# GpSimd takes operand sums, high halves, weight splits and output squares of layer one

### Which function is being tuned?

```python
def _attn_ref(q, k, v, tau):                       # q, k, v: (1, 6016, 256)
    qn = q / (np.linalg.norm(q, axis=1, keepdims=True) + 1e-06)
    kn = k / (np.linalg.norm(k, axis=1, keepdims=True) + 1e-06)
    s = kn.transpose(0, 2, 1) @ qn / tau           # 256 x 256
    s = s - s.max(-1, keepdims=True)
    a = np.exp(s)
    a /= a.sum(-1, keepdims=True) + 1e-09
    return (v @ a)

def _moe_ref(x, w_in, w_out):                      # layer one, d_ff 2048
    h = x @ w_in
    g = np.where(h >= 1, h, np.where(h <= -1, 0.0, (h + 1) ** 2 / 4))
    return g @ w_out

def _moe2_ref(x, w_gate, w_val, w_out, rms_g):     # layer two, d_ff 1536
    rms = np.sqrt(np.mean(x * x, axis=-1, keepdims=True) + 1e-06)
    xn = x / rms * rms_g
    g = xn @ w_gate
    silu = g * (1.0 / (1.0 + np.exp(-g)))
    return (silu * (xn @ w_val) @ w_out)
```

### Which lines change?

GpSimd makes `xc_sum` for all tiles but the later ones of layer two, `xc_high` for the tiles after the first of layer one, `w1_high(1)` to `w1_high(7)`, the splits of `w_out` of layer one (high part alone for the first quarter), the squares of `y` with their sum for the tiles of layer one, the scale columns of each tile (`scale_s`), and a few high halves of layer two's weights. ScalarE and VectorE lose those instructions. The alternate operand buffers `xs` now hold all seven products instead of two. VectorE's remaining work for the next tile is spread over the pairs in another order, and `maximum(n1 - 1, 1)` stands ahead of the first `combine`. Two of the four late output pieces are issued after `p3` instead of before it. The first tile's scale comes from the sum of squares of `v` (ScalarE) in place of the largest absolute value (VectorE), and `w_out` of layer two is surveyed by squares on ScalarE in place of peaks on VectorE.

```diff
-PIECES1 = {"p6": 1, "p4": 3, "p5": 4}
+PIECES1 = {"p6": 1, "p4": 3, "p5": 2, "p3": 2}
...
-        xs_hi = at("xs_hi", XS, [P, 2, BANK], F16)
-        xs_lo = at("xs_lo", XS + 2048, [P, 2, BANK], F16)
+        xs_places = [(XS, i) for i in range(4)] + [(GA + 4096, i) for i in range(2)] + [(XC + 22528, 0)]
...
+            def xc_sum(X, i):
+                n = half(X % WT)
+                if X == 0:
+                    pool.wait_ge(v0_copied, 2 if i else 1)
+                elif X < WT:
+                    pool.wait_ge(vT_ready, 4 * X)
+                else:
+                    pool.wait_ge(x_ready, 2 * CT * (X - WT + 1))
...
+            def xc_high(X, p):
+                n, slot = half(X), PRODUCTS[p][1]
+                pool.wait_ge(x_scale_ready, X + 1)
+                pool.wait_ge(xsum_ready, 4 * X + (1 if p in ("p1", "p2") else 3 if p == "p7" else 4))
+                if X >= 2:
+                    pool.wait_ge(made[p], groups_before(X - 1))
+                nc.gpsimd.tensor_scalar(xc_pair(X, p)[0][:, 0:n], xraw[:, slot, 0:n], column(X_SCALE, X), None,
+                                        ALU.mult).then_inc(xc_hi_ready, 1)
+
+            def scale_s(X):
+                pool.wait_ge(x_scale_ready, X + 1)
+                pool.wait_ge(w_scale_ready, 1)
+                a, both = column(X_SCALE, X), column(V_BOTH, X)
+                step(nc.gpsimd.tensor_scalar(both, column(UNIT, X), W_UNIT, None, ALU.mult))
+                nc.gpsimd.tensor_scalar(column(S_DOMAIN, X), a, W_SCALE, None, ALU.mult)
+                nc.gpsimd.tensor_scalar(column(S_HALF, X), a, W_SCALE, 0.5, ALU.mult, ALU.mult)
+                nc.gpsimd.tensor_scalar(column(S_ROOT, X), column(ROOT, X), W_ROOT, None, ALU.mult)
+                step(nc.gpsimd.tensor_scalar(column(Y_SCALE, X), both, 2.0 ** 19, 2.0 ** -15, ALU.mult, ALU.max))
+                nc.gpsimd.tensor_scalar(column(G_SCALE, X), both, 2.0 ** 15, 2.0 ** -19, ALU.mult,
+                                        ALU.min).then_inc(s_scale_ready, 1)
+                pool.wait_ge(o_scale_ready, 1)
+                nc.gpsimd.tensor_scalar(column(Y_SCALE, X), column(Y_SCALE, X), O_UNIT, None,
+                                        ALU.mult).then_inc(y_scale_ready, 1)
...
+            def w1_high(p):
+                pool.wait_ge(w_scale_ready, 1)
+                pool.wait_ge(w1sum_ready, w1_sums_until(p))
+                pool.wait_ge(w1_hi_ready, p + 1)
+                nc.gpsimd.tensor_scalar(w1c_hi[p][:], w1c_raw[p][:], W_SCALE, None, ALU.mult).then_inc(w1_hi_ready, 1)
+
+            def wo1_high():
+                pool.wait_ge(o_scale_ready, 1)
+                nc.gpsimd.tensor_scalar(wo1_hi[:, 0:4, :], wo1_raw[:, 0:4, :], O_SCALE, None,
+                                        ALU.mult).then_inc(wo1_hi_ready, 1)
+
+            def split_wo1(i):
+                rows = slice(4 * i, 4 * i + 4)
+                pool.wait_ge(o_scale_ready, 1)
+                step(nc.gpsimd.tensor_scalar(wo1_raw[:, rows, :], wo1_raw[:, rows, :], O_SCALE, None, ALU.mult))
+                step(nc.gpsimd.tensor_copy(wo1_hi[:, rows, :], wo1_raw[:, rows, :]))
+                pool.wait_ge(wo1_split, i)
+                for u in (rows.start, rows.start + 2):
+                    last = nc.gpsimd.tensor_tensor(wo1_lo[:, u:u + 2, :], wo1_raw[:, u:u + 2, :],
+                                                   wo1_hi[:, u:u + 2, :], ALU.subtract)
+                last.then_inc(wo1_split, 1)
+
+            def y_squares(i):
+                n, y = half(i // 2), y_sb[i % 2]
+                pool.wait_ge(y_copied, i + 1)
+                pool.wait_ge(y_stored[i % 2], 16 * (i // 2 + 1))
+                for a in range(CT):
+                    last = nc.gpsimd.tensor_tensor(y[:, a, 0:n], y[:, a, 0:n], y[:, a, 0:n], ALU.mult)
+                last.then_inc(ysq_ready, 1)
+                pool.wait_ge(ysq_ready, i + 1)
+                nc.gpsimd.tensor_tensor(y[:, 0, 0:n], y[:, 0, 0:n], y[:, 1, 0:n], ALU.add).then_inc(ysum_ready, 1)
...
+            def wc_high(j, part):
+                pool.wait_ge(wsum_ready, 4 * j + 4)
+                pool.wait_ge(made["p3"], N1 - PAIRS1 + 2 * j + 2)
+                pool.wait_ge(last_scale_ready, 1)
+                s = slice(0, 4) if part == 0 else slice(4, 7)
+                nc.gpsimd.tensor_scalar(wc_hi[j][:, s], wc_raw[j][:, s], C_SCALE, None,
+                                        ALU.mult).then_inc(wc_hi_ready, 1)
+
+            def wo2_high():
+                pool.wait_ge(wo2_loaded[0], 16)
+                pool.wait_ge(last_scale_ready, 1)
+                nc.gpsimd.tensor_scalar(wo2_hi[:, 0:4, :], wo2_raw[:, 0:4, :], O2_SCALE, None,
+                                        ALU.mult).then_inc(wo2_hi_ready, 1)
+
+            def wo2_lower(i):
                 pool.wait_ge(wo2_hi_ready, i + 1)
                 rows = slice(4 * i, 4 * i + 4)
                 nc.gpsimd.tensor_scalar(wo2_down[:, rows, :], wo2_hi[:, rows, :], 1.0 / SHIFT, None,
                                         ALU.mult).then_inc(wo2_down_ready, 1)
 
+            xc_sums(0)
+            w1_sums(1)
+            w1_high(1)
+            w1_sums(2)
+            w1_high(2)
+            w1_high(3)
+            wo1_high()
+            w1_sums(4)
+            split_wo1(1)
+            w1_high(4)
+            w1_sums(6)
+            xc_sums(1)
+            w1_high(5)
+            split_wo1(2)
+            w1_high(6)
+            for p in ("p1", "p2", "p7"):
+                xc_high(1, p)
+            scale_s(1)
+            split_wo1(3)
+            w1_high(7)
+            for p in ("p6", "p4", "p5", "p3"):
+                xc_high(1, p)
+            for T in range(1, WT - 1):
+                xc_sums(T + 1)
+                y_squares(2 * T - 2)
+                y_squares(2 * T - 1)
+                for p in ("p1", "p2"):
+                    xc_high(T + 1, p)
+                scale_s(T + 1)
+                for p in ORDER[2:]:
+                    xc_high(T + 1, p)
+            wc_high(0, 0)
+            wc_high(0, 1)
+            xc_sums(WT)
+            wo2_high()
+            wo2_lower(0)
+            wc_high(1, 0)
+            wc_high(1, 1)
+            wo2_lower(1)
+            wo2_lower(2)
...
                     relu(n1 - 1, 3)
+                    square(n1 - 1, 1)
+                if p == 1 and T:
+                    copy_y(T - 1, 1)
                 spare(s1, "p1", c11_ready, n1, n, n1 % 2, s1_ready)
-                if n1:
-                    square(n1 - 1, 1)
-                else:
+                if n1 == 0:
                     w1_copy_both(2)
-                    w1_high(1)
                 spare(s7, "p7", c22_ready, n1, n, 3, s7_ready)
                 spare(s2, "p6", c21_ready, n1, n, n1 % 2, s2_ready)
                 if n1 == 0:
-                    w1_high(2)
-                if n1 == 4:
-                    w1_high(6)
-                if n1 in (5, 6):
-                    xc_high(1, ("p1", "p2")[n1 - 5])
-                if last and p in (4, 6):
-                    wc_high(p // 2 - 2, 1)
-                if last and p == 5:
-                    wo2_high(0)
-                if into:
+                    wo1_squares(3)
+                if into and last:
                     xc_high(T + 1, "p7")
-                if p == 0 and T:
-                    xc_high(T, "p5")
-                if p == 1 and T:
-                    copy_y(T - 1, 1)
                 if n1:
                     g_high(n1 - 1, 1)
                 relu(n1, 0)
-                if p == 0 and T:
-                    xc_high(T, "p3")
                 square(n1, 0)
                 if n1 == 0:
                     w1_copy_both(4)
-                    wo1_high(0)
-                if n1 == 1:
-                    w1_high(3)
-                if n1 == 2:
-                    wo1_high(2)
-                if into:
+                if into and last:
                     xc_high(T + 1, "p6")
                 relu(n1, 2)
-                if n1 == 1:
-                    wo1_high(1)
-                if n1 in (2, 3):
-                    w1_high(n1 + 2)
-                if n1 == 5:
-                    w1_high(7)
-                if n1 == 6:
-                    wo1_high(3)
                 if p == 0 and T:
                     copy_y(T - 1, 0)
-                if 1 <= T < WT - 1:
-                    if p in (2, 3):
-                        y_squares(2 * T + p - 4)
-                    if T == WT - 2 and p == 4:
-                        root_mean_square(0)
-                if last:
-                    if p in (3, 5):
-                        wc_high(p // 2 - 1, 0)
-                if p == PAIRS1 - 2 and T:
+                if 1 <= T <= SURVEYS and p == 1:
+                    wo2_squares(T - 1)
+                if T == WT - 2 and p == 4:
+                    root_mean_square(0)
+                if last and p == PAIRS1 - 2:
                     xc_high(T + 1, "p1")
                 g_high(n1, 0)
```

(207 more changed lines are left out.)

168 lines of the change are left out of this document (76 added, 92 removed).

### What does the profiler show before the change?

One profiled execution on the slowest core, in us unless ns is written; L12 is line 12 of the kernel. 1 busy time (PEld: TensorE's weight loads), 2 busy tenths in 40 slices (PEclk: granted clock), 3 DMA queues, 4 the chain that ended last, 5 costly groups with the idle time before them and its releaser, 6 DMA issues.

```text
span 1083.6 us, 14659 instructions
## 1 busy us (share of the span) xinstructions
PE 1046.6 (97%) x4984; PEld 503.9 (47%) x4984; DVE 928.4 (86%) x1373; ACT 822.0 (76%) x1148; POOL 39.8 (4%) x43
## 2 busy tenths in 40 slices
PE   9989999999999999999999999999999999999998
PEld 8854344434434434444444444444444444444565
DVE  6988998998898998889999998887888788787765
ACT  6679898889889889989898767557657656656655
POOL 0360000000000000000011100000000000000000
PEclk9999999999999999999999999999999999999999
DMA  9911202201211201003214001102012011011012
GB/s 356 309 25 19 80 1 60 52 26 44 54 40 39 35 1 40 1 1 98 59 50 125 16 1 40 28 13 76 18 20 59 1 20 32 23 20 20 2 20 54
DMA packets 112698, 53.50 MB, mean 49 GB/s; under 512 B 85616, under 2 KB 100592, under 8 KB 112624
## 3 DMA queue, kind: packets, MB, share of 16 engines
q1 hardware_dynamic: 112480, 52.32, 17.3%
q10 hardware_dynamic: 144, 0.26, 0.1%
HBM read 40.24 MB, written 12.32 MB: 49 GB/s over the span
## 4 chain that ended last, share of the span: by engine, by line
PE 52%; DVE 23%; ACT 13%; issue 11%; POOL 0%; ACTq 0%; DVEq 0%; POOLq 0%
PE ps L1633 10%; PE ps L1635 10%; PE ps L1634 10%; PE ps L1676 4%; PE ps L1677 4%; PE ps L1675 4%; DVE h_sb L1006 4%; PE ps L1711 4%; ACT q_sb L653 3%; ACT q_sb L659 3%; DVE g_lo L1022 3%; DVE h_sb L1016 2%; ACT g_hi L588 2%; DVE h_sb L1012 2%; DVE h_sb L1013 2%
## 5 line engine op out<-in xcount | busy, mean ns | idle before, releaser
L588 ACT ACTIVATE s<-ps 128x512 f32<-128x512 f32 (+1 forms) x360 | 200.3, 583 | 20.6 <-PE ps L1635 19.3
L1633 PE MATMUL ps<-xc_hi,wc_hi 128*128 128x512 f16 (+1 forms) x504 | 188.9, 375 | 2.8 <-ACT s L588 1.6
L1635 PE MATMUL ps<-xc_hi,wc_lo 128*128 128x512 f16 (+1 forms) x504 | 188.8, 375 | 0.0
L1634 PE MATMUL ps<-xc_lo,wc_hi 128*128 128x512 f16 (+1 forms) x504 | 188.8, 375 | 0.0
L1653 PE MATMUL ps<-g_hi,wo_hi 128*128 128x512 f16 (+1 forms) x384 | 144.9, 377 | 20.1 <-DVE g_lo L1022 19.9
L588 ACT ACTIVATE h_hi<-cg 128x512 f16<-128x512 f32 (+1 forms) x144 | 88.8, 620 | 86.1 <-DVE cg L1128 75.2
L1654 PE MATMUL ps<-g_lo,wo_hi 128*128 128x512 f16 (+1 forms) x384 | 144.2, 376 | 0.0
L1655 PE MATMUL ps<-g_hi,wo_lo 128*128 128x512 f16 (+1 forms) x384 | 144.1, 375 | 0.0
L588 ACT ACTIVATE g_hi<-h_sb,sc 128x1024 f16<-128x1024 f32 (+1 forms) x96 | 108.3, 1128 | 44.8 <-DVE h_sb L1013 31.9
L1022 DVE SCALAR_TENSOR_TENSOR g_lo<-h_sb,sc,g_hi 128x1024 f16<-128x1024 f32 (+1 forms) x96 | 120.3, 1253 | 24.3 <-ACT g_hi L588 24.0
L1107 DVE SCALAR_TENSOR_TENSOR h_lo<-h_hi,cg 128x512 f16<-128x512 f16 (+1 forms) x144 | 97.4, 676 | 23.2 <-ACT h_hi L588 21.9
(11 more groups left out here) (176 smaller groups left out, 1573.9 us busy)
## 6 DMA issues: line engine op xcount, KB each, us to landing
y_scratch<-y_sb SPq DMA_DIRECT2D x10, 512.0 KB, 3.0
xraw<-y_scratch SPq DMA_DIRECT2D x10, 512.0 KB, 4.4
out_dram<-outT_sb SPq DMA_DIRECT2D x80, 64.0 KB, 1.9
vstage<-in_v_dram SPq DMA_DIRECT2D x64, 64.0 KB, 2.3
qk_sb<-in_q_dram SPq DMA_DIRECT2D x7, 512.0 KB, 12.5
qk_sb<-in_k_dram SPq DMA_DIRECT2D x7, 512.0 KB, 13.1
wo_raw<-in_moe_w_out_dram SPq DMA_DIRECT2D x7, 512.0 KB, 9.7
w_in_raw<-in_moe_w_in_dram SPq DMA_DIRECT2D x4, 512.0 KB, 9.8
```

The costliest lines, as they stand in the source:

```text
L588: return nc.scalar.activation(dst, src, ACT.Copy, **kw)
L1633: nc.tensor.matmul(dst, w_h, x_h, start=p in ("p1", "p2", "p7"), stop=False, skip_group_check=True)
L1634: nc.tensor.matmul(dst, w_h, x_l, start=False, stop=False, skip_group_check=True)
L1635: nc.tensor.matmul(dst, w_l, x_h, start=False, stop=True, skip_group_check=True).then_inc(made[p], 1)
```

### How fast was the old version?

| what | value |
|---|---|
| time, median of 3 runs | 1084.71 us (1084.62 to 1086.07) |
| profiled execution, its own time | 1085.74 us |
| its span | 1083.6 us |
| PE busy | 1046.6 us (97%) |
| DVE busy | 928.4 us (86%) |
| ACT busy | 822.0 us (76%) |
| POOL busy | 39.8 us (4%) |
| mean granted TensorE clock | 0.998 of full speed |
| 110 to 530 us (layer one), PE busy | 400.4 of 420 us |
| the same stretch, DVE and ACT busy | 379.8 and 370.3 us |
| 700 to 1000 us (layer two), PE busy | 299.7 of 300 us |
| 700 to 800 us: PE matmuls | 463 in 99.7 us busy |

### What was predicted before the run?

TensorE was taken to set the end, with layer two full and about 20 us of layer-one waits to be had; 17 back less 2 for the start gave 1084.7 - 15 = 1069.7, predicted 1070 us, range 1060 to 1081.

### What happened to the run time?

Slower: a run takes 2.2% more time than it did.

The changed kernel takes 1109.13 us, median of 4 runs (1108.45 to 1109.51), beside 1084.85 us for the kernel before: a ratio of 1.0221 with a 95% interval of 1.0203 to 1.0239, 24.3 us slower. The forecast was 1070 us.

What follows compares the result with a forecast made beforehand.

Steps and rivals of the forecast that it cites:

- The bound: Whole kernel: TensorE sets the end, layer two busy 299.7 of 300 us, layer one idle about 20 us in 420.
- I expect 17 back: Layer one: of about 20 us of TensorE waits to be had, 17 us return; 17.1 us is one wait for g's low half.
- The move of two pieces behind the last product: Each layer-one pair: six matmuls at 0.22 us put p3 about 1.3 us earlier against the late pieces; longest wait 1.0 us.
- GpSimd can hide its work in a tile: Layer one: GpSimd takes some 25 us of added work in an 80 us tile and can hide it; only the first is tight.
- the sum: Whole kernel: 17 us back less 2 for the start, 1084.7 - 15 = 1069.7 us.
- its worst case: GpSimd slower or slowing VectorE, low halves wait, first tile loses 10 us: 1092 us; slower had chance 0.06 overall.
- The relief of the two engines: Per layer-one tile of eight pairs: VectorE loses about 4 to 5 us, ScalarE 7 us; 0.5 and 0.9 us a pair.
- 2 us for the start: First tile: deduction because a first output weight half behind three weight halves can hold pair one by 2 to 4 us.

### Why was the prediction wrong?

**The main cause was not in the forecast at all.** It spoke of the work moved to GpSimd and of two late output pieces, and took the rest of the order of layer one as given. But the change, as its diff shows, also put ScalarE's late square (1.15 us) and, once a tile, a copy of `y` ahead of its spare copy of the first product, which takes that product out of its PSUM bank. TensorE's fourth product adds onto that bank, so it waits for the copy in nearly every pair. This move of ScalarE's work, made alone in the kernel before with no new work on GpSimd, gave 1112.03 us against 1084.67 us, and raised TensorE's wait for ScalarE's copies from 5.6 to 49.0 us. In the changed kernel, with the first high half of `w_out` given back to ScalarE, putting the whole old order back (ScalarE's, VectorE's and the places of the pieces) took 21.9 us off (1101.83 to 1079.91 us). ScalarE's part alone was not put back there.

**The bound was read rightly.** The forecast said that TensorE sets the end, that layer two is full, and that layer one loses 17.1 us of 420 in waits for VectorE's low half of `g`. Layer two stayed full (TensorE busy 299.5 of 300 us from 700 to 1000 us), and what layer one lost stayed in the time.

**The step that failed: "I expect 17 back", the whole wait for VectorE's low half of `g` counted as time gained.** That wait did fall, from 17.1 to 2.0 us in that stretch. But it counts the one operand that came last; it was taken as time that would be free once it was gone. The spare copy, another operand of the same loop, cost TensorE only 0.6 us in the whole of 110 to 560 us before. A list of waits does not show how much later that copy could have come, and the change used this slack up: from 110 to 530 us the new wait is 24.6 us. A shorter chain for one operand came with a longer one for another, and the time followed the longer.

**The move of two pieces behind the last product, expected to put that product 1.3 us earlier in every pair, was no gain as built.** Together with the late maximum first on VectorE, and without ScalarE's part, it left 14.8 of 19.9 us of the wait for `g_lo`, brought 7.9 us of waits for VectorE's combine, and cost 6.6 us (1091.27 us). The pieces were not tried alone, so how the 6.6 us divide between them and VectorE's order is open.

**That GpSimd can hide its work in a tile was right behind the first tile, but the price of contention was missing from the sum.** Over the span of the changed kernel TensorE never waits for GpSimd's new work directly, and VectorE waits for it twice (8.0 and 2.4 us, both for weight halves). But the sum put GpSimd's effect on VectorE at nothing. With the same kind of load on GpSimd that nobody waits for, the kernel before took 7.9 us longer (1093.76 against 1085.85 us); the load was lighter than the changed kernel's (112.5 against 159.6 us busy from 110 to 530 us), so the price there is not measured. The forecast had contention only in its worst case. With the weight half and the old order both put back, the changed kernel took 1079.91 us, 0.9951 of before and 5.9 us below it. This is a gain of 5.9 us where the forecast had 15. The relief of the two engines, the contention and the change's smaller parts (VectorE's spread over the pairs, the buffers, the surveys) are all in it; the moved work was not tried by itself.

**The first tile: right mechanism, wrong size.** The forecast saw that the first high half of `w_out`, behind three weight halves on GpSimd, would hold pair one by 2 to 4 us, and its sum had 2 us for the start. VectorE waited 8.0 us for it and TensorE 7.5 us. Given back to ScalarE alone, it returned 7.3 us (1109.13 to 1101.83 us).

**The parts, by subtraction:** 7.3 us for the weight half and 21.9 us for the order, less the 5.9 us that the rest gains, are 23.3 us. The 1.0 us that is left of the 24.3 is only the difference between the kernel before beside one set of runs and beside the other (1084.85 and 1085.85 us). So these parts are steps from one kernel to the next, and that they close confirms nothing. What confirms the order is its cost in the kernel before, 24.7 us (1110.51 against 1085.85 us).

The Trainium skill, page "SBUF — State Buffer", section "SBUF: two separate sides", says that VectorE and GpSimd share one pair of SBUF ports, held by one of them at a time, and that VectorE needs it for operations with two SBUF inputs while GpSimd reads SBUF. The trace agrees on which instructions suffer: `maximum` with two SBUF inputs went from 745 to 926 ns in the changed kernel, and the same shape with one input in PSUM stayed at 742 and 739 ns. The section also says that the loser blocks until the other's whole instruction is over; no run here shows that. The longest `g_lo` in the changed kernel took 2.14 us, and the longest in the kernel before 1.29.

### What carries over to other kernels?

Where one engine is nearly full and waits a little in every round, write down for each of its operands how much slack it has, not only which one ended the wait; a reorder that shortens the last chain spends the slack of the next one, and the copy that frees an accumulator bank comes ahead of arithmetic that is needed later. Move work to an idle engine and change the order of the busy ones in separate runs: here the first, with the change's smaller parts and but for one weight half, was a gain of 5.9 us, hidden under a loss of 22 us from the second. Before giving the idle engine the first operand of a pipeline, add up what stands ahead of it in its own queue.

### What did the runs show of the hardware that was not expected?

- GpSimd lengthens VectorE's three-operand instructions with two SBUF inputs, and not those with one input in PSUM: at 128x512 f32 the first went from 745 to 780 ns on the mean when GpSimd was given work that nobody waits for, and to 926 ns in the changed kernel, while the second stayed between 738 and 742 ns. With nobody waiting for GpSimd, 112.5 us of its work (ten f32 operations of 512 elements and seven scalings for each of four tiles) cost the kernel 7.9 us (1085.85 to 1093.76), about 0.07 us for each busy microsecond of GpSimd.
- The lengthening is uneven. In that run early `maximum` grew from 1283 to 1362 ns and `g_lo` only from 1274 to 1291 ns, while in the changed kernel `g_lo` grew to 1433 ns. That it goes by which instruction stands beside GpSimd's in time is a guess; no run varied only that.
- GpSimd's own times vary for one shape. Its four sums of 128x512 f32 at the start took 1272 ns on the mean in the kernel before and (1.27 + 4.15) / 4 = 1.36 us in the changed one, which has the same sums there; while they ran, VectorE had no instruction with two SBUF inputs in either kernel. Over the whole changed kernel the sums took 1623 ns on the mean, the four that begin at 101.87 us 1.64 us each, with `g_lo` and `maximum` (two SBUF inputs) on VectorE beside them. This agrees with both engines paying for one another, but no run varied only that, and why the sum of the two squares of `y` took 2048 ns on the mean is open.
- TensorE's granted clock fell in the first tile, and back. In the changed kernel it fell to 0.50 of full speed, the level of 1.2 GHz, while TensorE sat in its 7.5 us wait, and was at 1.00 again from 86 us. That wait is not needed for it: in the kernel before, where TensorE was busy 0.51 of the 2 us from 74 us and 1.09 of the next 2, the clock fell to the same level. Three stretches of the changed kernel, then two of the kernel before (columns as above):

```profile
78.00:80.00 2.00, 0.00 (x0) 0.00 (x0) 2.00 (x2) 0.00 (x0) 1.95 (x2) 0.57 0.00 0
80.00:82.00 2.00, 0.00 (x0) 0.00 (x0) 2.00 (x2) 0.00 (x0) 1.92 (x2) 0.50 0.03 8
82.00:84.00 2.00, 1.69 (x5) 0.59 (x6) 2.00 (x4) 0.00 (x0) 2.00 (x2) 0.50 0.00 0
```

```profile
76.00:78.00 2.00, 1.09 (x4) 0.34 (x5) 2.00 (x3) 2.00 (x5) 1.86 (x2) 0.88 0.04 8
78.00:80.00 2.00, 2.00 (x6) 0.76 (x5) 1.59 (x3) 0.94 (x3) 1.92 (x3) 0.50 0.00 0
```
